# Key softmax of the next batch at other chunks, and the router's strips summed in strips of 32

### What is the reference?

```python
# attention: q, k, v are (4, 8, 576, 64)
q_s = softmax(q, axis=-1)
k_s = np.exp(k - np.max(k, axis=2, keepdims=True))      # maximum along the sequence
k_s = k_s / (np.sum(k_s, axis=2, keepdims=True) + 1e-09)
kv = np.einsum('bhsd,bhse->bhde', k_s, v)
x = np.einsum('bhsd,bhde->bhse', q_s, kv)               # -> (4, 576, 512)
# mixer
h = np.maximum(xt @ w_tok1, 0.0) @ w_tok2               # over tokens, 256 wide
u = x + h.transpose(0, 2, 1)
x = u + np.maximum(u @ w_ch1, 0.0) @ w_ch2              # over channels, 1536 wide
# router: eight logits and one local gate per token
logits = np.einsum('bsd,de->bse', x, w_gate)
local_gate = sigmoid(np.einsum('bsd,de->bse', x, w_local))
e = argmax(logits) if s == 0 or local_gate < 0.5 else prev_e
out[b, s] = softmax(logits)[e] * (np.maximum(x[b, s] @ w1[e], 0.0) @ w2[e])
```

### What was edited?

Two places change. In the table, `kmax2` of group 0 moves from chunk 3 to chunk 4, `mT` from 6 to 5, `ksub`, `ksub2` and `kexp` from 7 to 6, and `kexp2` from 8 to 7. In `logits_turn`, each product with a block of 128 (or 32) tokens as the weights is cut into products of 32 tokens, each of which writes its own 32 partitions of the PSUM tile; `STRIP` is 32, and the blocks are 128, 128 and 32 tokens, so 3 products become 9.

```diff
         AT = {
-            ("kmax", 0): 3, ("kmax2", 0): 3, ("mT", 0): 6, ("ksub", 0): 7, ("ksub2", 0): 7, ("kexp", 0): 7,
-            ("kexp2", 0): 8, ("qmax", 0): 4, ("qmax2", 0): 5, ("qexp", 0): 7, ("qexp2", 0): 7, ("qrec", 0): 7,
+            ("kmax", 0): 3, ("kmax2", 0): 4, ("mT", 0): 5, ("ksub", 0): 6, ("ksub2", 0): 6, ("kexp", 0): 6,
+            ("kexp2", 0): 7, ("qmax", 0): 4, ("qmax2", 0): 5, ("qexp", 0): 7, ("qexp2", 0): 7, ("qrec", 0): 7,
...
                 for i, (at, size) in enumerate(BLOCKS):
-                    last = pe.matmul(bank[6][0:size, HS + i * R:HS + (i + 1) * R], lgp[:, at:at + size], strips[:, :], start=True, stop=True)
+                    for a in range(0, size, STRIP):
+                        last = pe.matmul(bank[6][a:a + STRIP, HS + i * R:HS + (i + 1) * R], lgp[:, at + a:at + a + STRIP], strips[:, :],
+                                         start=True, stop=True)
                 last.then_inc(lg_ready, 1)
```

### Where does the old version spend its time?

One profiled execution on the slowest core, in us unless ns is written; L12 is line 12 of the kernel. 1 busy time (PEld: TensorE's weight loads), 2 busy tenths in 40 slices (PEclk: granted clock), 3 DMA queues, 4 the chain that ended last, 5 costly groups with the idle time before them and its releaser, 6 DMA issues.

```text
span 735.1 us, 14256 instructions
## 1 busy us (share of the span) xinstructions
PE 718.1 (98%) x4920; PEld 654.5 (89%) x4921; DVE 305.1 (42%) x640; ACT 234.8 (32%) x452; POOL 134.8 (18%) x167
## 2 busy tenths in 40 slices
PE   7998999999999999999999999999999999999997
PEld 7798999999999999999999999878888888888885
DVE  5765242225242225242224823686524652122531
ACT  2773052024052024042021034314425542222531
POOL 4574020002020002020000015003121312121311
PEclk9999999999999999999999999999999999999999
DMA  9942222012222012100010340205904461111000
GB/s 219 381 100 49 50 72 59 1 34 54 45 66 65 1 34 54 44 30 4 1 35 4 115 161 6 62 15 202 348 32 134 165 253 56 37 43 37 31 24 12
DMA packets 71996, 57.64 MB, mean 78 GB/s; under 512 B 54892, under 2 KB 57228, under 8 KB 71952
## 3 DMA queue, kind: packets, MB, share of 16 engines
q1 hardware_dynamic: 68432, 47.58, 21.6%
q0 software_dynamic: 3520, 9.44, 3.7%
HBM read 48.79 MB, written 10.31 MB: 80 GB/s over the span
## 4 chain that ended last, share of the span: by engine, by line
PE 93%; DVE 4%; ACT 2%; issue 0%; POOL 0%; POOLq 0%; DVEq 0%
PE bank L639 40%; PE bank L780 16%; PE bank L805 15%; PE bank L571 5%; PE bank L602 3%; PE bank L792 2%; PE bank L594 2%; PE bank L668 2%; PE bank L722 1%; PE bank L514 1%; PE bank L542 1%; PE bank L559 1%; PE bank L581 1%; PE bank L647 1%; PE bank L656 1%; ACT qb L902 1%
## 5 line engine op out<-in xcount | busy, mean ns | idle before, releaser
L639 PE MATMUL bank<-u_h,wc_h 128*128 128x288 f32 x384 | 117.6, 306 | 2.0 <-DVE hid_l L1468 2.0
L639 PE MATMUL bank<-hid_h,wc_h 128*128 128x288 f32 x384 | 115.0, 300 | 0.0
L639 PE MATMUL bank<-hid_l,wc_h 128*128 128x288 f32 x384 | 113.2, 295 | 0.0
L639 PE MATMUL bank<-u_h,wc_l 128*128 128x288 f32 x384 | 113.2, 295 | 0.0
L639 PE MATMUL bank<-u_l,wc_h 128*128 128x288 f32 x384 | 113.1, 294 | 0.0
L639 PE MATMUL bank<-hid_h,wc_l 128*128 128x288 f32 x384 | 113.0, 294 | 0.0
L780 PE MATMUL bank<-wslots,xgT_h 128*128 (+1 forms) x344 | 110.6, 402 | 0.8 <-DVE xgT_l L1459 0.8
L805 PE MATMUL bank<-wslots,hT_h 128*128 (+1 forms) x336 | 104.1, 391 | 0.8 <-DVE hT_l L1671 0.8
L1468 DVE SCALAR_TENSOR_TENSOR hid_l<-bank,hid_h 128x288 fp32r<-128x288 f32 x96 | 43.1, 454 | 117.4 <-ACT hid_h L978 117.3
L978 ACT ACTIVATE hid_h<-bank 128x288 fp32r<-128x288 f32 x96 | 39.3, 409 | 116.7 <-PE bank L639 116.3
L805 PEld LDWEIGHTS bank<-wslots,hT_h 128*128 128x128 f32 x336 | 62.7, 188 | 14.5 <-DVE hT_l L1671 1.1
(11 more groups left out here) (270 smaller groups left out, 1068.9 us busy)
## 6 DMA issues: line engine op xcount, KB each, us to landing
w1raw<-in_moe_w_dram SPq DMA_DIRECT2D x20, 512.0 KB, 5.7
w2raw<-in_moe_w_dram SPq DMA_DIRECT2D x20, 512.0 KB, 4.8
wc_raw<-in_moe_w_ch_dram SPq DMA_DIRECT2D x8, 768.0 KB, 11.8
vb<-in_v_dram SPq DMA_DIRECT2D x32, 128.0 KB, 3.2
x_rows<-x1n SPq DMA_DIRECT2D x16, 256.0 KB, 2.3
kb<-in_k_dram SPq DMA_DIRECT2D x24, 128.0 KB, 2.9
qb<-in_q_dram SPq DMA_DIRECT2D x24, 128.0 KB, 2.9
qraw<-in_q_dram SPq DMA_DIRECT2D x2, 512.0 KB, 4.6
```

Of the source, the lines that this page charges most:

```text
L639: last = pe.matmul(to, lhsT, rhs, start=(m == 0), stop=(m == len(mms) - 1))
```

### How fast was the old version?

| | |
|---|---|
| time, median of 3 runs | 736.21 us (736.06 to 737.39) |
| the profiled execution | 736.84 us, its span 735.1 us |
| PE busy | 718.1 us, 98% of the span, 4920 instructions |
| DVE busy | 305.1 us, 42% |
| ACT busy | 234.8 us, 32% |
| POOL busy | 134.8 us, 18% |
| chain that ended last | PE 93%, DVE 4%, ACT 2% |
| granted TensorE clock | 0.998 of full speed |

### What did the forecast say?

TensorE, busy for 98% of the span, was taken as the bound, so only its gaps or own work count. The terms -3.1 + 0.4 - 0.4 + 0.3 = -2.8 gave 733.4 us, range 732.3 to 735.0.

### Faster or slower?

Run time stayed within half a per cent, down by 0.38%.

| | before | after |
|---|---|---|
| time, median | 736.21 us (735.83 to 739.37, 7 runs) | 733.91 us (733.21 to 734.45, 7 runs) |
| the profiled execution, its span | 736.84, 735.1 us | 734.45, 732.7 us |
| instructions of PE | 4920 | 5016 |

The ratio is 0.9962, with a 95% interval of 0.9948 to 0.9976: the kernel is faster by 2.3 us by the medians. The waits of PE over the whole span of the kernel after are these (total us, times, longest us); they answer to the earlier trace rows.

The account below looks back on a forecast made before the run.

Parts of the forecast that it names:

- the three waits for the key exponential go, for 3.1 us: Before the key-value products, once a batch: with the exponential about 2 us ahead, TensorE's three waits vanish, -3.1 us.
- nothing comes back behind them: Behind the query sums: the hid_l comes about when TensorE is through, so no new wait is expected there.
- the maxima's transposes wait 0.2 us in batches 1 and 2: Later maxima stand behind the next chunk's hid_l while their transposes come one chunk earlier: about 0.2 us, twice, +0.4.
- batch 0 trades a wait of 2.0 us for one of 1.6, for 0.4 us: In batch 0 the 2.0 us wait for hid_l becomes about 1.6 at the maxima's transposes, -0.4 us.
- the router's narrow products cost 0.3 us in eight turns: Router's turn, 6 instructions in 0.50 us becoming 18 with narrow weights: 0 to +1.0 over eight turns, taken as +0.3.
- The 35 ns: Price per product taken from the 64-wide products, 1.39 / 40, to estimate the router's narrow ones.
- the forecast's upper guess of 0.63 us: Router's turn: its 18 narrow instructions at 35 ns each would make 0.63 us; 27 ns would leave 0.50.
- The way to slower, 83 ns for each narrow product: Router's turn: narrow products cost as much as full ones, eight turns add 8 us, giving 741.4 us; slower had chance 0.05.

### Why was the prediction right, and where its steps were wrong?

The prediction was 733.4 us in a range of 732.3 to 735.0, and 733.91 us was measured (736.21 us before, ratio 0.9962). That the time is right is in good part luck: two errors nearly cancelled. The forecast took 3.1 us from the new table and charged 0.3 us for the router's narrow products. By the traces the table gives 1.5 us, 1.6 us less than forecast, and the narrow products give 1.1 us, 1.4 us more.

The main cause of the gain is that ScalarE's last key exponential now comes ahead of the query exponentials, and TensorE no longer waits 1.02 us for it in each of three batches. That is 3.06 us, of which the new order gives back half. The narrow products add the other 1.1 us. With the table alone changed, the trace gains 1.5 us between the first transposes and the last batch's router (734.48 us against 736.85 us); with the narrow products alone it gains 1.1 us (735.63 us).

- **That the three waits for the key exponential go, for 3.1 us:** right. None is left in the trace. The exponential was expected to end about 2 us ahead of the products; in batch 1 it ends at 171.87 us and they start at 173.62 us, 1.75 us later.
- **That nothing comes back behind them:** wrong, and it is the step that failed in the table. The forecast looked at the hid_l (the low part of a hidden tile, from VectorE) that comes behind the query sums and not at the other thing that hangs on those sums. From the query exponentials the path goes over the sums and reciprocals on VectorE to the scaling on GpSimd (2.48 us), and from there to the query transposes behind the next chunk. Before, TensorE came to them at 178.39 us, about when GpSimd was through (from 175.81, 2.48 us long). It now comes 1.7 us earlier and GpSimd only 1.1 us earlier, and the transposes stop halfway: 0.39 us a batch, 1.2 us in all. With those transposes one chunk later the kernel took 732.58 us, and exactly these 1.2 us were gone from the trace.
- **That the maxima's transposes wait 0.2 us in batches 1 and 2:** the wait was right at 0.19 us and its price was not. Here a wait costs more than its idle time: the two transposes take 0.44 us behind it and 0.22 us without one. That is 0.42 us a batch, 0.84 us where 0.4 was charged. With the two maxima back at their chunk the kernel took 732.84 us, and the trace gains 0.39 and 0.41 us in these batches, against 0.20 us lost in batch 0.
- **That batch 0 trades a wait of 2.0 us for one of 1.6, for 0.4 us:** right. The wait is 1.7 us and the gain 0.45 us. The maxima still take 0.93 and 1.37 us beside GpSimd's splits of the weights, against 0.42 us each in the other batches; they end at 55.13 and 56.54 us, each 0.28 us behind the end of a split (54.85 and 56.26 us). The Trainium skill (SBUF — State Buffer, "Who interferes with whom") says that a VectorE instruction with two SBUF inputs contends with a GpSimd instruction that reads SBUF, for a pair of ports that is locked exclusively; the trace agrees, with 1.37 against 0.42 us for the same maximum.
- **That the router's narrow products cost 0.3 us in eight turns:** wrong in size and sign, as the price of one product was taken from another place. The 35 ns belong to the key-value products, which are 64 columns wide with 65 moving columns. The 18 instructions of a turn take 0.29 us, 16 ns each, against 0.50 us for the 6 wide ones. What makes them cheap is that neighbours write different strips of 32 partitions: nine more such products cost 0.20 us a turn when each wrote the next strip, and 0.57 us when all wrote the same. So the forecast's upper guess of 0.63 us for 18 such instructions is near what they take in one strip, and what it left out is that they overlap. The Trainium skill (TensorEngine Tiling (Array Packing), "Tiling Modes") says that tiles of the array can load weights and multiply in parallel; the trace agrees, with 0.20 against 0.57 us.
- **The turns that give nothing:** not seen ahead. Five of the eight turns keep their 0.22 us. In the first half of batches 0 to 2 the chunk behind the turn waits for VectorE: at the first turn it starts 0.51 us after VectorE begins with hid_l, before and after the change alike.
- **The way to slower, 83 ns for each narrow product:** it did not come. Its 741.4 us adds 8 us on top of a forecast that already holds the 0.3 us for these products; by its own terms it is 741.1 us.

What stays open: both remedies at once (transposes later and maxima back) were not tried, and it is not shown why a wait costs 0.2 us beyond its idle time at the transposes and nothing beyond it at the key-value products. The total between the medians also holds a part that no cause of this change explains, since the start and the routed stage differ by some tenths of a microsecond from one execution to the next.

### What carries over to other kernels?

When a step is moved ahead to end a wait, follow everything that is released later than it. The engine that no longer waits reaches the next consumer sooner by the whole wait, and every producer that was just in time must move by as much; here GpSimd's scaling moved by 1.1 us where TensorE moved by 1.7. Do not count a new wait on TensorE by its idle time alone: at the transposes here it cost 0.2 us more, at the key-value products nothing more. And where many small products are needed, let neighbours write different strips of partitions, and price them from such products and not from wider ones.

### What did the runs show of the hardware?

- Narrow products (128 x 32 weights, 9 moving columns, 2 instructions each in float32) cost 11 ns an instruction when added in turning strips (0.20 us for 18) and 32 ns in one strip (0.57 us for 18). The Trainium skill (TensorEngine Tiling (Array Packing), "Performance Considerations") puts the overhead of a matmul at about 60 cycles; 60 cycles at 2.4 GHz would be 25 ns, an estimate. The products in one strip lie above that, those in turning strips below it.
- TensorE's transposes took 0.44 us for two behind a wait of 0.19 us, and 0.22 us for the same two in a stream without a wait. Not every wait has this extra: the 40 key-value products took 1.39 us both behind a wait of 1.02 us (before) and without it (after), and each batch became shorter by 1.02 us when the wait went.
- The same maximum on VectorE (64x256 float32) took 1.37 us beside GpSimd's float32 subtractions and 0.42 us without them.
